# Attention in tiles of 128 tokens with q stationary, mean squares along the free axis

**Profiler page.** One profiled execution on the slowest core, in us unless ns is written; L12 is line 12 of the kernel. 1 busy time (PEld: TensorE's weight loads), 2 busy tenths in 40 slices (PEclk: granted clock), 3 DMA queues, 4 the chain that ended last, 5 costly groups with the idle time before them and its releaser, 6 DMA issues.

```text
span 716.6 us, 8343 instructions
## 1 busy us (share of the span) xinstructions
PE 684.8 (96%) x3216; PEld 562.1 (78%) x3216; DVE 275.5 (38%) x534; ACT 242.9 (34%) x482; POOL 102.2 (14%) x72
## 2 busy tenths in 40 slices
PE   7887669999999999999999999999899999999998
PEld 5765458888888889988888888888688888888886
DVE  1999952111311122131111411214854545454542
ACT  2765542222222223222222222223443434343432
POOL 0364975000000000000000001706500000000000
PEclk9998989999999999999999999999999999999999
DMA  8982333000000000000000000301100000000001
GB/s 277 343 294 89 106 109 108 1 1 0 1 1 0 1 0 2 1 0 1 1 1 0 1 0 1 118 0 31 33 31 16 29 16 31 15 30 16 30 16 44
DMA packets 12551, 32.12 MB, mean 45 GB/s; under 512 B 1760, under 2 KB 3040, under 8 KB 12512
## 3 DMA queue, kind: packets, MB, share of 16 engines
q1 hardware_dynamic: 12512, 31.60, 13.2%
HBM read 26.87 MB, written 4.72 MB: 44 GB/s over the span
## 4 chain that ended last, share of the span: by engine, by line
PE 87%; DVE 6%; issue 5%; DMA 1%; ACT 0%; SPq 0%; DVEq 0%
PE bank L298 23%; PE bank L300 23%; PE bank L299 23%; PE bank L412 4%; PE bank L413 4%; PE bank L414 4%; PE bank L428 2%; PE bank L312 2%; DVE cv L656 1%; DVE yv L649 1%; PE bank L379 1%; DMA kvt<-kv_pairs 1%; DVE cv L661 1%; PE bank L321 1%; DVE kv L638 0%
## 5 line engine op out<-in xcount | busy, mean ns | idle before, releaser
L676 DVE TENSOR_TENSOR g_lo<-gb,g_hi 128x512 fp32r<-128x512 f32 (+1 forms) x80 | 57.9, 724 | 297.1 <-ACT g_hi L512 297.1
L505 ACT ACTIVATE gb<-bank 128x512 f32<-128x512 f32 (+1 forms) x80 | 44.3, 554 | 292.5 <-PE bank L300 292.5
L298 PE MATMUL bank<-g_hi,wout_hi 128*128 128x512 f32 (+1 forms) x320 | 118.7, 371 | 5.5 <-DVE g_lo L676 5.5
L298 PE MATMUL bank<-xs_hi,win_hi 128*128 128x512 f32 (+1 forms) x320 | 121.0, 378 | 2.7 <-DVE yv L649 2.4
L300 PE MATMUL bank<-xs_hi,win_lo 128*128 128x512 f32 (+1 forms) x320 | 119.6, 374 | 0.0
L299 PE MATMUL bank<-xs_lo,win_hi 128*128 128x512 f32 (+1 forms) x320 | 119.3, 373 | 0.0
L299 PE MATMUL bank<-g_lo,wout_hi 128*128 128x512 f32 (+1 forms) x320 | 118.5, 370 | 0.0
L300 PE MATMUL bank<-g_hi,wout_lo 128*128 128x512 f32 (+1 forms) x320 | 118.4, 370 | 0.0
L298 PEld LDWEIGHTS bank<-g_hi,wout_hi 128*128 128x128 f32 x320 | 60.5, 189 | 16.9 <-issue 5.9
L298 PEld LDWEIGHTS bank<-xs_hi,win_hi 128*128 128x128 f32 x320 | 60.5, 189 | 15.6 <-POOL win_lo L256 2.9
L300 PEld LDWEIGHTS bank<-xs_hi,win_lo 128*128 128x128 f32 x320 | 60.4, 189 | 11.6
(11 more groups left out here) (70 smaller groups left out, 850.5 us busy)
## 6 DMA issues: line engine op xcount, KB each, us to landing
kvt<-kv_pairs SPq DMA_DIRECT2D x16, 512.0 KB, 10.5
stage<-w_in SPq DMA_DIRECT2D x12, 512.0 KB, 3.6
stage<-w_out SPq DMA_DIRECT2D x12, 512.0 KB, 3.5
qs<-qt SPq DMA_DIRECT2D x16, 288.0 KB, 10.2
out<-ot SPq DMA_DIRECT2D x18, 256.0 KB, 2.0
kvt<-kv_pairs SPq DMA_DIRECT2D x16, 64.0 KB, 11.4
ones<-ones_in SPq DMA_DIRECT2D x1, 64.0 KB, 4.7
ident<-ident_in SPq DMA_DIRECT2D x1, 64.0 KB, 3.4
```

The lines of the kernel that those rows point to most:

```text
L298: nc.tensor.matmul(dst, w_hi, x_hi, start=start, stop=False)
L505: nc.scalar.activation(gb[s % 2][:, 0:n], h_ps[s % 4][:, 0:n], ACT.Mish).then_inc(g_done, 1)
L676: vec.tensor_tensor(g_lo[s % 2][:, 0:n], gb[s % 2][:, 0:n], g_hi[s % 2][:, 0:n], ALU.subtract).then_inc(glo_done, 1)
```

**Old kernel.**

- median of 3 runs: 720.53 us (719.54 to 722.01)
- profiled execution: 719.26 us
- its span, first to last instruction: 716.6 us
- mean granted TensorE clock: 0.988
- busy over the span: TensorE 684.8 us (96%), VectorE 275.5, ScalarE 242.9, GpSimd 102.2

**Reference program.**

```python
# q, k, v: (4 batches, 8 heads, 576 tokens, 64)
kv = np.einsum('bhsd,bhse->bhde', k, v)
out = np.einsum('bhsd,bhde->bhse', q, kv)
rms = np.sqrt(np.mean(out * out, axis=-1, keepdims=True) + 1e-06)
attn = out / rms * g_norm
x = attn.transpose(0, 2, 1, 3).reshape(2304, 512)
# then h = x @ w_in (512 x 2048), g = h * tanh(softplus(h)), x = g @ w_out
# then h = x @ w2_in (512 x 1024), SoLU and layer norm over 1024, out = ln @ w2_out
```

**Change tried.** The attention goes over 18 tiles of 128 tokens and all 8 heads. q is now the stationary operand and the block-diagonal `kvb` the moving one, so that a tile has tokens on the partitions and 512 features along the free axis. Tiles that straddle two batches are made of two segments. The squares are summed along the free axis by a VectorE reduction to 128x8; root (one ScalarE function, `Abs_reciprocal_sqrt`), its square and the Newton step work on 128x8 numbers. VectorE multiplies the tile by the factor spread over 64 columns; four transposes bring it back to features on the partitions (`turn_x`), and ScalarE writes it into `X` with the gain as its scale (`keep_x`). The ones matmul goes. K, V and q of a batch are loaded in whole batches (batch 0's K,V by pair) with other waits on SP; the identity is loaded at the start. K,V of a whole batch are multiplied together with three transposes between the pairs. The split of the first 512 tokens moves from GpSimd to VectorE. `up(0)` comes behind the last tile.

```diff
-            for g in range(NP):
-                b, c, n = g // KC, g % KC, g // KC % 2
+            for b in range(B):
+                n = b % 2
                 if b >= 2:
-                    sp.wait_ge(kv_mm, g - 2 * KC + 1)
+                    sp.wait_ge(kv_mm, b - 1)
...
+                if b == 0:
+                    for c in range(KC):
+                        sp.dma_start(kvt[n][:, c, 0:SC, :], kv_main[b, :, c]).then_inc(kv_in0[c], 16)
+                        sp.dma_start(kvt[n][0:SR, c, SC, :], kv_rest[b, :, c]).then_inc(kv_in0[c], 16)
+                else:
+                    sp.dma_start(kvt[n][:, :, 0:SC, :], kv_main[b]).then_inc(kv_in[b], 16)
+                    sp.dma_start(kvt[n][0:SR, :, SC, :], kv_rest[b]).then_inc(kv_in[b], 16)
                 if b >= 2:
-                    sp.wait_ge(att_mm, 2 * (g - 2 * KC + 1))
-                sp.dma_start(qs[n][:, c, :], qt[b, :, c, :]).then_inc(q_in[n][c], 16)
+                    sp.wait_ge(att_mm, ENDS[b - 2])
+                sp.dma_start(qs[n][:, :, :], qt[b]).then_inc(q_in[b], 16)
...
-                        pool.wait_ge(kv_mm, NP)
-                        pool.wait_ge(att_mm, NU - UB)
-                    if n == 3:
-                        pool.wait_ge(att_x, NU)
+                        pool.wait_ge(kv_mm, B)
+                        pool.wait_ge(att_mm, ENDS[B - 2])
+                    if n == 4:
+                        pool.wait_ge(att_mm, NT)
+                        pool.wait_ge(att_x, NT)
...
+            def attend(t):
+                if t >= 4:
+                    pe.wait_ge(att_y, t - 3)
+                for b, s, n, r in segments(t):
+                    if s <= P:
+                        pe.wait_ge(kv_sb, 2 * (b + 1))
+                        pe.wait_ge(q_in[b], 16)
+                    for c in range(KC):
+                        last = nc.tensor.matmul(o_ps[t % 4][r:r + n, c * P:(c + 1) * P], qs[b % 2][:, c, s:s + n],
+                                                kvb[b % 2][:, c, :], start=True, stop=True)
+                last.then_inc(att_mm, 1)
+
+            def turn_x(t):
+                pe.wait_ge(att_y, t + 1)
+                if t >= 2:
+                    pe.wait_ge(att_x, t - 1)
+                for c in range(KC):
+                    last = nc.tensor.transpose(x_ps[t % 2][:, c * P:(c + 1) * P], xk[t % 3][:, c * P:(c + 1) * P],
+                                               ident[:, :])
+                last.then_inc(att_t, 1)
...
+            for c in range(KC):
+                pair_kv(0, c)
+            for t in range(NT):
+                if t in STARTS[1:]:                 # tiles 4, 9, 13
+                    for c in range(KC):
+                        pair_kv(STARTS.index(t), c)
+                        if c < XL:                  # XL = 3
+                            turn_x(t - XL + c)
+                attend(t)
+                if t - XL >= opened(t):             # opened(t): the last of the tiles 0, 4, 9, 13 up to t
+                    if t == XL:
+                        pe.wait_ge(ident_dma, 16)
+                    turn_x(t - XL)
+            up(0, (0, 1))
+            turn_x(NT - 3)
+            up(0, (2, 3))
+            turn_x(NT - 2)
             up(1, (0, 1))
-            mean_square(NU - 1)
+            turn_x(NT - 1)
             up(1, (2, 3))
...
+            def square(t):
+                nc.scalar.activation(sq[t % 2][:, :], o_ps[t % 4], ACT.Square).then_inc(att_sq, 1)
+            def first_root(t):
+                nc.scalar.activation(rt[t % 3][:, :], ms[t % 3][:, :], ACT.Abs_reciprocal_sqrt, bias=rms_eps[:, :], scale=1.0 / D
+                                     ).then_inc(att_rt, 1)
+            def keep_x(t):
+                nc.scalar.activation(X[:, :, bass.ts(t, P)], x_ps[t % 2].rearrange("p (c q) -> p c q", c=KC), ACT.Copy,
+                                     scale=gn[:, :]).then_inc(att_x, 1)
...
+            def mean_square(t):
+                vec.tensor_reduce(ms[t % 3][:, :], by_head(sq[t % 2][:, :]), AX_X, ALU.add).then_inc(att_ms, 1)
+                vec.tensor_scalar(msa[t % 3][:, :], ms[t % 3][:, :], 1.0 / D, RMS_EPS, ALU.mult, ALU.add
+                                  ).then_inc(att_a, 1)
+            def scale_out(t):
+                vec.tensor_tensor(rsq[:, :], rt[t % 3][:, :], rt[t % 3][:, :], ALU.mult).then_inc(att_r2, 1)
+                vec.scalar_tensor_tensor(out=rc[:, :], in0=msa[t % 3][:, :], scalar=-0.5, in1=rsq[:, :],
+                                         op0=ALU.mult, op1=ALU.mult).then_inc(att_c, 1)
+                vec.scalar_tensor_tensor(out=rf[:, :], in0=rc[:, :], scalar=1.5, in1=rt[t % 3][:, :],
+                                         op0=ALU.add, op1=ALU.mult).then_inc(att_r, 1)
+                vec.tensor_tensor(by_head(xk[t % 3][:, :]), by_head(o_ps[t % 4]),
+                                  rf[:, :].unsqueeze(2).to_broadcast([P, H, D]), ALU.mult).then_inc(att_y, 1)
...
+            kv_blocks(0)
+            for t in range(NT):
+                mean_square(t)
+                if t - 1 >= opened(t):
+                    scale_out(t - 1)
+                if t + 1 in STARTS:
+                    scale_out(t)
+                    if t + 1 == STARTS[2]:
+                        x_parts(0, (0, 1))
+                    if t + 1 == STARTS[3]:
+                        x_parts(0, (2, 3))
+                    kv_blocks(STARTS.index(t + 1))
+            scale_out(NT - 1)
```

More of the change, by code:

```diff
@@ L31, with segments, opened @@
 JU = NJ // U1
[L32 to L41, removed]
+XL = 3
+def segments(t):
+    found, at = [], t * P
+    while at < (t + 1) * P:
+        b, s = divmod(at, S)
+        n = min(S - s, (t + 1) * P - at)
+        found.append((b, s, n, at - t * P))
+        at += n
+    return found
+STARTS = [max(0, b * S // P) for b in range(B)]
+ENDS = [((b + 1) * S + P - 1) // P for b in range(B)]
+def opened(t):
+    return max(n for n in STARTS if n <= t)
 ORDER = ([("in", n) for n in range(U1 // 2 + 1)]
@@ L72, in build @@
         tiny = sb("tiny", [P, 2, 16])
+        ident = sb("ident", [P, P])
+        ms = [sb(f"ms{n}", [P, H]) for n in range(3)]
+        msa = [sb(f"msa{n}", [P, H]) for n in range(3)]
+        rt = [sb(f"rt{n}", [P, H]) for n in range(3)]
+        rsq = sb("rsq", [P, H])
+        rc = sb("rc", [P, H])
+        rf = sb("rf", [P, H])
         ra = ExitStack()
@@ L81, in build @@
         rb = ExitStack()
[L82 to L94, removed]
+        kvt = [sb("kvt0", [P, KC, SC + 1, 2 * P], F32, rb)]
+        qs = [sb("qs0", [P, KC, S], F32, rb)]
+        kvb = [sb(f"kvb{n}", [P, KC, P], F32, rb) for n in range(2)]
+        sq = [sb(f"sq{n}", [P, DM], F32, rb) for n in range(2)]
+        xk = [sb(f"xk{n}", [P, DM], F32, rb) for n in range(3)]
+        kvt.append(sb("kvt1", [P, KC, SC + 1, 2 * P], F32, rb))
+        qs.append(sb("qs1", [P, KC, S], F32, rb))
         rb.close()
         rb = ExitStack()
-        gap = sb("gap", [P, 4608 - 6 * TB], F32, rb)
         gb = [sb(f"gb{n}", [P, TB], F32, rb) for n in range(2)]
@@ L300, in mm3, with pair_kv @@
                 return nc.tensor.matmul(dst, w_lo, x_hi, start=False, stop=stop)
[L303 to L310, removed]
+            def pair_kv(b, c):
+                n = b % 2
+                if b == 0:
+                    pe.wait_ge(kv_in0[c], 32)
+                elif c == 0:
+                    pe.wait_ge(kv_in[b], 32)
+                    if b >= 2:
+                        pe.wait_ge(kv_sb, 2 * (b - 1))
+                for a in range(SC + 1):
@@ L311, in pair_kv @@
                     rows = P if a < SC else SR
-                    last = nc.tensor.matmul(kv_ps[:, c, :], kvt[n][0:rows, c, a, 0:P], kvt[n][0:rows, c, a, P:2 * P],
+                    last = nc.tensor.matmul(kv_ps[n][:, c, :], kvt[n][0:rows, c, a, 0:P], kvt[n][0:rows, c, a, P:2 * P],
                                             start=(a == 0), stop=(a == SC))
-                if chunks[-1] == SC:
+                if c == KC - 1:
                     last.then_inc(kv_mm, 1)
[L317 to L321, removed]
+            def attend(t):
[9 more added lines that the diff above has]
+                last.then_inc(att_mm, 1)
```

229 lines of the change are left out of this document (87 added, 142 removed).

**Outcome.** Run time went down by 1.2%.

The changed kernel takes 711.17 us (median of 4 runs, 710.5 to 713.8) beside 720.03 (4 runs, 718.84 to 722.01): ratio 0.9881, 95% interval 0.9847 to 0.9915. The prediction was 708.5, range 697 to 719. Its profiled execution took 710.98 us, its span was 709.2, 7.4 less than before.

A forecast was written before the change was run, and what follows sets the result against it. Attention before `down(0)`, with VectorE held by GpSimd, was taken as the only part to change, TensorE being busy behind it. Span 716.6 - 12.0 = 704.6, plus 2.66 outside it = 707.3, plus 1.27 = 708.5 us; range 697 to 719.

The forecast's parts named there:

- The gain of 12.0 in the attention: Attention ahead of the feed-forward: first `down` matmul, `down(0)`, was to start at 86.7 us instead of 98.67.
- The walk: Batch-by-batch schedule of the attention: batch 1's K,V landed 20.8, multiplied by 27.4, last batch's first square 66.3, `down(0)` 86.7 us.
- The tile in 3.58 us: VectorE's 128-token attention tile under running GpSimd: small operations pass two per GpSimd boundary, so two boundaries, one unit, 3.58 us.
- The small prices: Attention costs: undisturbed VectorE tile 2.06 us, reduction 0.65, first attention matmul near 15, last product to `down(0)` 2.5.
- Three or four boundaries per tile: Rivals on GpSimd holding VectorE's tile: three boundaries, 5.4 us a tile, 720.4 us (chance 0.12); four, 7.2, 729.7 (0.06).
- little holding: Rival: VectorE's small operations pass, or GpSimd is held instead; gain 25.9 us, 694.6 us total (chance 0.27).
- Late loads: Rival case, loads or tables (chance 0.05): a whole-batch transfer lands late, costing up to 10 us.
- SP's wait for `att_mm`: SP's new waits in the load queue: met at about 30.4 and 36 us, before the queue runs dry, costing nothing.

The follow-up runs named there:

- b_shift: Kernel before plus an unused tensor of 896 bytes per partition behind `tiny`, so weights start where the changed kernel has them: 713.65 us, ratio 0.9900 to before.
- b_pad128: Kernel before plus an unused tensor of 128 bytes behind `tiny`, putting weight tiles on multiples of 256: 714.89 us, ratio 0.9906 to before.
- after: The changed kernel itself, first series: 711.17 us, ratio 0.9881 to the kernel before.
- a_pairs: Changed kernel with K,V loaded and awaited pair by pair for all four batches: 710.52 us, ratio 0.9855 to the kernel before.
- before: The kernel without the change: 720.03 us in the first series.
- a_shift: Changed kernel plus an unused tensor of 128 bytes in front of the weights: 717.11 us, ratio 0.9959 to the kernel before.
- b_pad256: Kernel before plus an unused tensor of 256 bytes behind `tiny`, leaving weights 128 bytes off a multiple of 256: 721.24 us, ratio 0.9994 to before.
- after_again: The changed kernel, unchanged, run again on the chip of the layout runs: 708.87 us, ratio 0.9834 to the kernel before.
- a_psum: Changed kernel with `msa`, `rsq` and `rc` in a PSUM bank, three banks for the tiles instead of four: 699.23 us, ratio 0.9710 to the kernel before.
- a_unit: Changed kernel with weight units 1 and 2 loaded ahead of SP's wait on `att_mm`: 709.25 us, ratio 0.9830 to the kernel before.
- a_nonewton: Changed kernel without `msa`, `rsq`, `rc` and `rf`, so the Newton step isn't computed: 690.31 us, ratio 0.9594 to the kernel before.
- b_down: Kernel before with `gap` 128 bytes longer, so `g_hi`, `g_lo` and `wout` start at multiples of 256, `win` stays off: 722.9 us, ratio 1.0023 to before.

**Why the prediction came out as it did.**

The number was within 2.7 us of the median, and most of that is luck: a gain of 12 us was forecast in the attention and none elsewhere; 1.4 to 6.0 us came from the attention, some 4 by the most direct comparison, and 5.6 to 7.2 from a cause that the prediction didn't have.

1. **The step that failed: "From 98.67 us, where the first `down` starts, to the end ... the diff touches nothing that runs there. So the question is only how much earlier than 98.67 us `down(0)` can start."** The diff touched no instruction there and every address. By `b_shift` the layout is worth 7.2 us (1.0% of 720.88), by `b_pad128` 5.6 (714.89 against 720.46), and the traces as 617.93 - 612.47 = 5.5 behind `down(0)`: 384.14 - 379.28 = 4.9 between the gates and 226.54 - 225.85 = 0.7 behind the last one. That 0.7 is the layout's gain less a cost of the clock, as windows from the last gate to the end show; `after`, then `a_pairs`:

```profile
483.54:709.20 225.66, 219.16 (x1032) 182.30 (x1030) 119.25 (x255) 94.22 (x185) 21.03 (x16) 0.99 0.07 26
484.70:708.70 224.00, 217.56 (x1032) 181.16 (x1030) 119.14 (x255) 94.17 (x185) 20.99 (x16) 1.00 0.07 27
```

At a granted clock of 1.00 the aligned layout takes 224.00 us there and the other one 226.54 (`before` and `a_shift`), 2.5 less. Nine of the ten aligned executions had one or two stretches at 0.50 near 500 us, behind an idle spell of 3.4 us of TensorE (3.0 in the other layout), which took 1.6 us or more of it back; of the four others only `b_pad256` had one. At equal clock the layout is worth 4.9 + 2.5 = 7.4 us.
2. **The same step, its second half.** `down(0)` isn't the end of the attention's influence. Without the 5.51 us of waiting ahead of it TensorE was granted 1.00 behind it and not 0.97 up to 150 us, and the next gate came 1.51 us sooner. `b_pad128`, with the aligned layout and the old attention, still takes 105.67 - 98.33 = 7.34, so this part belongs to the attention.
3. **The gain of 12.0 in the attention: 2.4 up to `down(0)` in the mean, 1.5 behind it.** The sum of 3.9 agrees with the 3.8 of `a_shift`, both with the spreads given above. The walk was late as follows (profiled execution, us, measured less predicted): K,V of batch 1 landed at 23.3 instead of 20.8, +2.5; their matmuls took 10.3 instead of 6.6, +3.7, since TensorE was granted half the clock from 25 to 30 us, behind an idle spell of 2.64 us (in `after_again`, where it came from work, 7.2, +0.6; in `a_pairs` and `a_psum` spells of 2.55 and 2.06 us were followed by a low clock too, and in `a_shift`, `a_unit` and `a_nonewton`, with none over 1.2, it was 1.00 from 20 to 30 us); from there to the first square of the last batch (73.3 against 66.3) another +0.8; the last batch took 23.0 instead of 17.9, +5.1; from the last product to `down(0)` 2.2 instead of 2.5, -0.3. Sum 11.8, the whole gain.
4. **The tile in 3.58 us** held: `xk` at 81.47, 85.20, 88.65, 92.16 and 95.65 is 3.55 apart in the mean, in two boundaries, the small operations in pairs, as read from the earlier trace rows. What was missed is the first tile behind an idle spell: from the first square to its `xk` 8.1 us. Its `msa` is held (2.28), then the next tile's reduction and `msa` come ahead of its own `rsq`, and `rc` (2.33) and `rf` (1.02) wait for one boundary each. The last batch is not five equal tiles but 8.1 and four of 3.55.
5. **The small prices** held: 2.00 undisturbed against 2.06, the reduction 0.68 against 0.65 and never held, the first attention matmul at 15.07, a single table for square and root, 2.2 against 2.5 at the end.
6. **The rivals.** Three or four boundaries per tile didn't occur in the steady run; little holding didn't either, and `a_psum` shows what it would have been worth: 9 to 12 us more, of the 14 that the prediction gave it. Late loads, priced at up to 10 us, were late by 2.5; `a_pairs` shows that loading by pair doesn't bring it back. SP's wait for `att_mm`, put at nothing because it would be met at 30.4 before the queue ran dry, was met at 35.7 behind a dry queue; `a_unit` shows that this cost nothing that the runs can tell.

Left open: why the start of a tile counts for a matmul and in which combination (`b_down`), since a kernel with `win` alone aligned and one for the moving operand alone weren't tried; and what the attention is worth within 1.4 to 6.0 us. The 1 us between `b_shift` and `b_pad128` is within their spreads.

**What to carry to other kernels.**

Compare two kernels at milestones, and look at the pitch of code that didn't change: a total can be right for a wrong reason, and every new tensor moves those allocated behind it. In a kernel that TensorE bounds, try where its operands start (here a pad of 128 bytes was worth 0.9%), and keep the matmul operands' starts fixed when a change is judged. Where GpSimd works without a pause, a chain of small VectorE operations on SBUF can cost whole GpSimd instructions (here 3.55 us a tile in place of 2.0); try each with an operand in PSUM, which was worth 9 to 12 us here.

**What the runs showed of the hardware.**

- The starts of fp32r operands modulo 256 bytes change the pitch of matmuls: 226.7 ns for 512 columns with `win`, `g` and `wout` all on a multiple, 230.3 with all three 128 off, 231.4 (5.554 / 24) with `win` alone off. With 256 columns it is the other way round: 2.880 us per step of 24 on a multiple (120.0 ns), 2.853 (118.9 ns) off it.
- Between two GpSimd instructions VectorE gets two operations of 8 columns through (1.11 us with the hold and 0.15, 0.96 and 0.17), but one of 288 (`X` passes at 84.61, L661 behind it waits 2.45 us).
- Small operations with a PSUM operand took 0.16 to 0.17 us each, all 72 of `a_psum`, also under running GpSimd, where `msa` and `rc` took up to 2.28 and 2.33 in SBUF.
- The same program, with its K,V matmuls starting at 23.27 and 23.16 us, was granted 0.50 of the clock from 25 to 30 us in one execution and 1.00 in another, worth 3 us.
